# Attention, routed experts and PReLU feed-forward on one core: the router's chain of small VectorE steps rewritten

## The edit

- In the last batch's last pair, the gate sums of the first three batches are turned before `attend`, and VectorE forms their routing values (`early_values`) ahead of `split_pre` and `copy_xT`. ScalarE widens these 12 columns, and TensorE turns them in between `gate`, `turn_gates` of the last batch and `turn_x`. After the last pair only the 4 columns of the last batch are formed, widened by VectorE and turned. The last copy into `x_tok` goes from VectorE to ScalarE, and the last `split_pre` ahead of `copy_xT`.
- In `rank`, the sum of a digit is formed from the fourth pass on with weights already shifted (`by_digit`, a magic number of 2^23 added), so that its float word is the number to be combined with; `base` for the next pass is made beside the chain. The conversion into `bits` falls away in passes 3 to 7, and the chain has one combination a pass in place of two.
- In `fill`, the sums are read from PSUM without copies, and the matrix `upto` holds what `place` and `past_end` did: four steps fewer between the sums and the slots. `first_row`, `w1_idx` and `w2_idx` are made after the flags instead of before them. The 16 one-hot comparisons of 112x112 are two comparisons of 8 columns each.
- The gathers of token rows of rounds 0 and 1 signal tile by tile, and `turn_first` turns the first tile before it waits for the second.
- The constants at the start take more steps on VectorE.

```diff
+        MAGIC, WEIGHED = float(1 << 23), 3
...
-        GATES_BANK = [0] * (B - 1) + [1]
+        GATES_BANK = [0] * (B - 1) + [B - 1]
+
+        LATER = [JT * (B - 1), G // 2]
...
-        RANK_STEPS, FILL_STEPS = 52, 21
+        RANK_STEPS, FILL_STEPS = 48, 16
         ROUND_STEPS = RANK_STEPS + FILL_STEPS
-        THR_READ, SUM_READ, IDX_READ = RANK_STEPS + 1, RANK_STEPS + 12, ROUND_STEPS
+        THR_READ, SUM_READ, IDX_READ = RANK_STEPS + 2, RANK_STEPS + 9, ROUND_STEPS
...
                     pool.indirect_dma_start(out=x_sel[:, t, :], out_offset=None, in_=x_rows,
-                                            in_offset=at(tok_idx[:, r % IDX_RING, t:t + 1])).then_inc(x_gathered, 16)
+                                            in_offset=at(tok_idx[:, r % IDX_RING, t:t + 1])
+                                            ).then_inc(first_gathered[t] if r < 2 else x_gathered, 16)
 
...
                     gate(*at(i - 1))
                 if not last_batch or i + 1 < PAIRS:
                     score(*at(i + 1), 0)
+                if last_batch and i == PAIRS - 1:
+
+                    pe.wait_ge(probs_done, probs_of(pair(b, i), 1, 0))
+                    for early in range(B - 1):
+                        turn_gates(early)
 
                 attend(*at(i), range(0, JT - 1))
                 if not last_batch or i + 1 < PAIRS:
...
+            def turn_suit(r, tiles):
+
+                for g in tiles:
+                    if g in (0, LATER[r]):
+                        pe.wait_ge((suit_wide_act, suit_wide)[(g > 0) == (r == 0)], r + 1)
+                    last = pe.transpose(psum[:, g // JT, P * (g % JT):P * (g % JT) + P], wide[:, g], ident[0:P, 0:P])
+                    if g % JT == JT - 1:
+                        last.then_inc(suit_turned, 1)
 
             pe.wait_ge(const_done, 1)
             turn_qk(0, 0)
...
                     work_on(b, i, False, False)
             for i in range(1, PAIRS):
                 work_on(B - 1, i, False, True)
+
+            turn_suit(0, range(0, JT))
             gate(B - 1, PAIRS - 1)
-
-            pe.wait_ge(probs_done, probs_of(pair(B - 1, PAIRS - 1), 1, 1))
-            for b in range(B):
-                turn_gates(b)
+            turn_suit(0, range(JT, 2 * JT))
+            turn_gates(B - 1)
+            turn_suit(0, range(2 * JT, 3 * JT))
             turn_x(B - 1, PAIRS - 1)
+            turn_suit(0, range(3 * JT, G))
 
 
 
             pieces = [0]
             routed = [0]
 
...
             def turn_first(r):
 
-                pe.wait_ge(x_gathered, 16 * TILES * (r + 1))
-                for i in range(DC // 2):
-                    for t in range(TILES):
+                for t in range(TILES):
+                    pe.wait_ge(first_gathered[t], 16 * (r + 1))
+                    for i in range(DC // 2):
                         for c in range(2):
                             at = P * (TILES * c + t)
                             last = pe.transpose(psum[:, SEL_BANK[r] + i, at:at + P],
                                                 x_sel[:, t, 128 * (2 * i + c):128 * (2 * i + c) + 128], ident[0:P, 0:P])
-                    last.then_inc(first_turned, 1)
+                        if t == TILES - 1:
+                            last.then_inc(first_turned, 1)
 
             def spread_thr(r):
                 pe.wait_ge(thr_done, r + 1)
+                if r == 0:
+                    pe.wait_ge(x_copied, x_out(pair(B - 1, PAIRS - 1)))
                 pe.wait_ge(sel_split, pieces[0])
                 routed[0] = ROUND_STEPS * r + THR_READ
                 pe.matmul(rt_thr, ones_f[:], thr_rows[:], start=True, stop=True).then_inc(thr_spread, 1)
...
-            turn_suit(0)
             spread_thr(0)
             sum_flags(0)
             sum_idx(0)
-            turn_suit(1)
+            turn_suit(1, range(G))
             turn_first(0)
...
             def widen(r):
-                act.wait_ge(suit_done, r + 1)
-                act.copy(wide[:, G // 2:G].rearrange("p g (e k) -> p g e k", e=E),
-                         suit[:, :, G // 2:G].rearrange("p e g -> p g e").unsqueeze(3).to_broadcast([P, G // 2, E, DIGIT])
+                some = slice(0, LATER[0]) if r == 0 else slice(LATER[1], G)
+                act.wait_ge(early_suit if r == 0 else suit_done, 1 if r == 0 else r + 1)
+                act.copy(wide[:, some].rearrange("p g (e k) -> p g e k", e=E),
+                         suit[:, :, some].rearrange("p e g -> p g e").unsqueeze(3).to_broadcast([P, some.stop - some.start, E, DIGIT])
                          ).then_inc(suit_wide_act, 1)
 
             widen(0)
+            act.wait_ge(x_turned, X_TURNED0 + pair(B - 1, PAIRS - 1) + 1)
+            act.copy(x_tok[:, :, 128 * (PAIRS - 1):128 * PAIRS], TB[0:P, :].rearrange("p (j d) -> p j d", j=JT)
+                     ).then_inc(x_copied, 1)
...
             dve.wait_ge(const_step, 5)
+            for i, shift in enumerate(SHIFTS[WEIGHED:]):
+                dve.tensor_scalar(by_digit[:, i], same_expert[:], float(1 << shift), None, ALU.mult).then_inc(digit_step, 1)
+            dve.wait_ge(digit_step, len(SHIFTS) - WEIGHED)
+            for i in range(len(SHIFTS) - WEIGHED):
+                dve.tensor_scalar(by_digit[:, i, 0:32:DIGIT], same_expert[:, 0:32:DIGIT], MAGIC, None, ALU.mult).then_inc(digit_step, 1)
+            dve.wait_ge(digit_step, 2 * (len(SHIFTS) - WEIGHED))
             for i in range(2):
                 dve.memset(same_expert[:, DIGIT * i:DIGIT * i + 1], 0.0)
             dve.tensor_copy(place_f[:], place_i[:]).then_inc(const_step, 1)
             dve.wait_ge(const_step, 6)
+            dve.memset(magic_word[:], MAGIC)
+            dve.memset(step_bits[:, len(SHIFTS):], 0).then_inc(digit_step, 1)
             for i, shift in enumerate(SHIFTS[1:]):
-                dve.tensor_scalar(step_bits[:, i + 1:i + 2], place_f[:], float(1 << shift), None, ALU.mult)
+                dve.tensor_scalar(step_bits[:, i + 1:i + 2], place_f[:], float(1 << shift), None, ALU.mult).then_inc(digit_step, 1)
+
+            dve.wait_ge(digit_step, 2 * (len(SHIFTS) - WEIGHED) + len(SHIFTS))
+            dve.tensor_tensor(next_bits[:, 1:], step_bits[:, 1:len(SHIFTS)], step_bits[:, 2:], ALU.bitwise_xor).then_inc(digit_step, 1)
+            dve.wait_ge(digit_step, 2 * (len(SHIFTS) - WEIGHED) + len(SHIFTS) + 1)
+            dve.tensor_tensor(next_bits[:, WEIGHED:], next_bits[:, WEIGHED:],
+                              magic_word[:].bitcast(I32).to_broadcast([128, len(SHIFTS) - WEIGHED]), ALU.bitwise_xor)
 
 
             dve.tensor_scalar(place_f[:], place_f[:], 1.0, None, ALU.max).then_inc(const_step, 1)
...
             dve.tensor_scalar(ident[:], iota_f[:, I_DIFF:I_DIFF + 128], 0.0, None, ALU.is_equal)
-            dve.tensor_scalar(upto[:], iota_f[0:P, I_DIFF:I_DIFF + P], 0.0, None, ALU.is_ge)
+
+            dve.tensor_scalar(below_row, iota_f[0:P, I_DIFF:I_DIFF + P], 0.0, -1.0, ALU.is_ge, ALU.add).then_inc(upto_step, 1)
+            dve.tensor_scalar(own_row, iota_f[0:P, I_DIFF:I_DIFF + P], 0.0, -float(N), ALU.is_equal, ALU.mult).then_inc(upto_step, 1)
+            dve.wait_ge(upto_step, 2)
+            dve.tensor_tensor(upto[:], below_row, own_row, ALU.add)
             dve.memset(ones_f[:], 1.0)
             dve.memset(ones_b[:], 1.0)
...
                     last = dve.tensor_tensor(here, here, part, ALU.add)
                 last.then_inc(gate_added, 1)
 
+            def gate_logits(b0, b1):
+
+                dve.wait_ge(gates_turned, b1)
+                return dve.tensor_copy(logits[:].rearrange("p (b j) e -> p b j e", b=B)[:, b0:b1],
+                                       psum[0:P, GATES_BANK[b0], 128 * b0:128 * b1]
+                                       .rearrange("p (b j r) -> p b j r", j=JT, r=GATE_ROWS)[:, :, :, 0:E])
+
+            def suits(then, some):
+
+                n = some.stop - some.start
+                then(dve.tensor_reduce(best[:, some], logits[:, some], AX_X, ALU.max))
+                then(dve.tensor_scalar(best[:, some], best[:, some], FLOOR, None, ALU.max))
+                then(dve.tensor_tensor(beaten[:, some], logits[:, some], best[:, some].unsqueeze(2).to_broadcast([P, n, E]), ALU.is_lt))
+                return dve.scalar_tensor_tensor(out=suit[:, :, some].rearrange("p e g -> p g e"), in0=beaten[:, some], scalar=NOT_BEST,
+                                                in1=logits[:, some], op0=ALU.mult, op1=ALU.add)
+
+            early = [0]
+
+            def early_values():
+
+                def then(ins):
+                    ins.then_inc(early_step, 1)
+                    early[0] += 1
+                    dve.wait_ge(early_step, early[0])
+
+                then(gate_logits(0, B - 1))
+                suits(then, slice(0, LATER[0])).then_inc(early_suit, 1)
+
             def split_pre(b, hp):
...
+                if last_batch and i == PAIRS - 1:
+                    early_values()
+                    split_pre(b, i)
                 copy_xT(*at(i))
```

(109 more changed lines are left out.)

## The computation

```python
def _attn_ref(q, k, v):                      # (4, 12, 448, 64)
    scale = 1.0 / np.sqrt(q.shape[-1])
    scores = scale * np.matmul(q, k.transpose(0, 1, 3, 2)) - np.log(q.shape[2])
    return np.matmul(1.0 / (1.0 + np.exp(-scores)), v)

def _moe_ref(x, w_gate, w1, w2):             # x (1792, 768), 8 experts, w1 768 x 1024, w2 1024 x 768
    N, E = x.shape[0], w_gate.shape[1]
    cap = N // E                             # 224
    flat = (x @ w_gate).flatten()
    assigned, counts = -np.ones(N), np.zeros(E)
    for idx in np.argsort(-flat):            # best pair of token and expert first
        tok, e = idx // E, idx % E
        if assigned[tok] >= 0 or counts[e] >= cap:
            continue
        assigned[tok] = e
        counts[e] += 1
    for e in range(E):
        mask = assigned == e
        out[mask] = np.maximum(x[mask] @ w1[e], 0.0) @ w2[e]
    return out

def _moe2_ref(x, w_in, w_out, alpha):        # d_ff 2048
    h = x @ w_in
    return (np.maximum(h, 0.0) + alpha * np.minimum(h, 0.0)) @ w_out
```

## Where the time went without the edit

| what | value |
|---|---|
| median of 3 executions | 1068.9 us (1068.49 to 1069.94) |
| the profiled execution: time, span of the core | 1074.37 us, 1072.7 us |
| PE busy | 978.1 us, 91% of the span |
| DVE busy | 588.4 us, 55% |
| ACT busy | 393.0 us, 37% |
| chain that ended last | PE 83%, DVE 10%, ACT 2%, DMA 1% |
| `hits` (L1348), 49 passes over values in SBUF | 101.6 us, 2074 ns each |
| PEclk, mean | 0.964 of full speed |

### One profiled run, no edit

How to read it: one execution, slowest core, us unless ns; L and a number is a source line. 1 busy time by engine, 2 the same in 40 slices (tenths; PEclk the granted TensorE clock), 3 DMA queues, 4 the chain that set the end, 5 groups by cost and what they waited for, 6 DMA issues and landing times.

```text
span 1072.7 us, 16546 instructions
## 1 busy us (share of the span) xinstructions
PE 978.1 (91%) x6340; PEld 841.6 (78%) x6340; DVE 588.4 (55%) x1454; ACT 393.0 (37%) x628; POOL 185.5 (17%) x202
## 2 busy tenths in 40 slices
PE   5999999806969999799999999999999999999994
PEld 3555555406969898699989998998899999989993
DVE  2344444597765836966954586497539637211110
ACT  4676777401042123346312224542222355122212
POOL 0010110105150010233301014350100325100001
PEclk9999999956979999999999999999999999999997
DMA  9799997317379586847777855679685446966501
GB/s 213 204 260 270 275 264 228 135 35 236 103 206 363 191 221 181 285 128 223 265 280 235 239 177 130 190 222 368 208 241 195 151 129 188 375 231 220 177 1 51
DMA packets 121476, 222.32 MB, mean 207 GB/s; under 512 B 51424, under 2 KB 69216, under 8 KB 121408
## 3 DMA queue, kind: packets, MB, share of 16 engines
q1 hardware_dynamic: 88064, 120.34, 35.7%
q0 software_dynamic: 21280, 91.59, 27.4%
q10 hardware_dynamic: 12064, 9.47, 3.4%
HBM read 184.84 MB, written 36.52 MB: 206 GB/s over the span
## 4 chain that ended last, share of the span: by engine, by line
PE 83%; DVE 10%; ACT 2%; DMA 1%; issue 1%; POOL 0%; SPq 0%; ACTq 0%; DVEq 0%; POOLq 0%
PE psum L886 19%; PE psum L874 19%; PE psum L821 11%; PE psum L851 11%; PE psum L633 7%; PE psum L617 7%; DVE hits L1348 4%; PE psum L816 2%; PE psum L601 2%; PE psum L846 2%; PE psum L644 1%; DVE unit L1243 1%; DMA stage<-x_rows,tok_idx 1%; PE psum L768 1%; PE psum L652 1%
## 5 line engine op out<-in xcount | busy, mean ns | idle before, releaser
L886 PE MATMUL psum<-g_high,unit 128*128 128x448 f32 x768 | 231.7, 369 | 6.4 <-DVE g_low L1271 6.2
L874 PE MATMUL psum<-y_high,unit 128*128 128x448 f32 x768 | 231.5, 369 | 4.6 <-ACT below L1021 4.3
L886 PEld LDWEIGHTS psum<-g_high,unit 128*128 128x128 f32 x768 | 144.3, 188 | 21.8 <-DVE g_low L1271 9.9
L874 PEld LDWEIGHTS psum<-y_high,unit 128*128 128x128 f32 x768 | 144.3, 188 | 18.8 <-ACT below L1021 5.8
L874 PE MATMUL psum<-y_low,unit 128*128 128x448 f32 x384 | 140.5, 366 | 0.0
L886 PE MATMUL psum<-g_low,unit 128*128 128x448 f32 x384 | 140.5, 366 | 0.0
L1243 DVE TENSOR_TENSOR unit<-raw,unit 128x768 fp32r<-128x768 f32 (+1 forms) x106 | 109.3, 1060 | 39.7 <-ACT unit L994 39.2
L1020 ACT ACTIVATE above<-psum 128x448 f32<-128x448 f32 x64 | 35.0, 546 | 246.2 <-PE psum L874 246.2
L821 PE MATMUL psum<-x_high,unit 128*128 128x224 f32 x672 | 119.8, 280 | 2.9 <-DVE unit L1243 2.9
L1266 DVE SCALAR_TENSOR_TENSOR below<-below,neg_alpha,above 128x448 f32<-128x448 f32 x64 | 43.8, 684 | 138.1 <-ACT below L1021 137.7
L851 PE MATMUL psum<-h_high,unit 128*128 128x224 f32 x672 | 117.2, 278 | 2.5 <-issue 2.5
(11 more groups left out here) (159 smaller groups left out, 1278.7 us busy)
## 6 DMA issues: line engine op xcount, KB each, us to landing
unit<-ffn_parts SPq DMA_DIRECT2D x120, 768.0 KB, 6.4
ffn_parts<-pre_parts POOLq DMA_DIRECT2D x24, 768.0 KB, 5.7
ffn_parts<-unit SPq DMA_DIRECT2D x8, 768.0 KB, 5.5
q_in<-in_q_dram SPq DMA_DIRECT2D x24, 224.0 KB, 3.9
k_in<-in_k_dram SPq DMA_DIRECT2D x24, 224.0 KB, 5.9
v_in<-in_v_dram SPq DMA_DIRECT2D x24, 224.0 KB, 6.2
x_rows<-x_tok POOLq DMA_DIRECT2D x8, 672.0 KB, 5.5
rank_in<-suit_flat POOLq DMA_DIRECT2D x6, 896.0 KB, 14.2
```

The source lines that it names most:

```text
L874: last = pe.matmul(psum[:, IN_BANK, 0:PAIR], w, y[:, c, :], start=(c == 0 and i == 0), stop=(c == DC - 1 and i == 2))
L886: last = pe.matmul(psum[:, OUT_BANK + d, 0:PAIR], w, g[:, m % 2, :], start=(m == 0 and i == 0), stop=(m == FC - 1 and i == 2))
```

## Forecast, written ahead of the run

Where the change acts, VectorE's dependent steps were taken as the bound, TensorE mostly idling at clock 0.50. The terms -6.5 + 0.6 - 1.2 - 1.5 + 1.0 = -7.6 us gave 1061.3 us, range 1057.0 to 1066.0.

## Timing with the edit

The edit saved 1.3% of the run time.

The changed kernel took 1057.34 us (median of 4 executions, 1056.94 to 1058.9), the kernel before 1069.42 us beside it: a ratio of 0.9873, interval 0.9855 to 0.9892, or 12.1 us less by the medians and 13.6 by the ratio. The gain forecast was 7.6 us.

The account below looks back on a forecast made before the run.

Parts of the forecast that it names:

- rounds 2 to 7: Later routing rounds, otherwise beside TensorE: thresholds and flags that TensorE waited for come sooner, about 1.5 us gained.
- The rest of the change: All outside the later rounds: 6.5 us gained in round 0, 0.6 lost after it, 1.2 gained in round 1, 1.0 lost at start.
- The chain of round 0: VectorE's dependent steps from the last gate sum to the token rows, TensorE mostly idle: together 6.5 us gained.
- From attention's end to the first pass: Round 0: 4 columns instead of 16 and a dropped copy and split cut 5.3 us to about 3.3, 2.0 gained.
- the eight passes: Round 0's rank passes: each removed step worth 0.19 us, `base` beside the chain costing 0.08, 1.5 us gained.
- from the thresholds to the token indices: Round 0's fill: thresholds' copy 0.2 us, row indices 0.4, four steps after the sums 0.9, wide comparisons 0.6, all gained.
- turning tile 0 while tile 1 lands: Token rows at round 0's end: turning the first tile early hides half of 2.50 us, 1.2 us gained.
- weight gathers nearer to the token gathers: Round 0's fill: weight gathers issued closer before the token gathers give back 0.3 us.
- Round 1: Before expert 1: TensorE's 5.3 us wait for token rows shortens by 1.2 us.
- The start: Longer constants, an estimated 1.9 us of VectorE steps before TensorE's first instruction, partly absorbed: 1.0 us lost.
- The clock after round 0: Products that now come before the clock has risen take back 0.6 us.
- The chance of a loss: Slower, chance 0.03: costlier broadcast comparisons and crowded VectorE and DMA queues delay splits and gathers every round, about 1072 us.

## Review

### Why the forecast fell short

**The main cause of the gain is in rounds 2 to 7, and that is the step that failed.** The prediction held that these rounds run beside TensorE's work and gave them 1.5 us, for thresholds and flags that come sooner. With their passes and fill alone put back as they were, the changed kernel took 0.9954 of the old time instead of 0.9873 and, timed again, 0.9888: they carry some 7 to 8.7 us of the 12 to 13.6.

Before, TensorE waited 12.4 us after 300 us for four things that VectorE's routing delays or stands close to: the thresholds and flags of the routing (3.7 us), `g_low` (6.2), the low part of the feed-forward layer's activations, which VectorE splits off between two passes, and the second product sets of the experts (2.5). The forecast was right for the first two, which fell by 1.5 us, and put the others at nothing. They fell by 3.2 us, to 4.1 and 1.4. All four together were 7.7 us in the changed kernel and back at 12.5 with the old rounds.

The clearest place is in the first feed-forward layer, where rounds 2 and 3 are found: from 425 to 455 us VectorE was busy 28.6 of 30 us, with passes and splits back to back, and TensorE was busy 25.3 us. It waited 1.68 and 1.66 us for `g_low`, 0.94 for the thresholds and, across the end of the stretch, 1.51 for the flags. In the changed kernel the same four waits are 1.22, 0.91, 0.58 and 0.81 us, 2.3 us less, and the whole layer takes 130.0 us instead of 133.5. Over the whole span VectorE is busy only 55%, which hides such a stretch.

The waits are not all of it. With the old rounds put back, the trace's stage after expert 1 was 7.9 us longer, 5.0 of it idle time of TensorE, 1.6 a stretch at half clock that the kernel before also has and the one with only the longer start does not, and 1.3 matmuls that stood a little further apart. The same kernel's traces differ by as much (118.3 and 120.5 us for the last feed-forward layer), so whether these 2.9 us belong to the old rounds stays open.

**Most of what rounds 2 to 7 gained is the passes.** With only the passes of rounds 2 to 7 put back, the kernel took 0.9933 of the old time, and its stage after expert 1 was 4.5 us longer in the trace. A pass is one chain that VectorE finishes before it turns to the split behind it, so the steps it sheds, 0.31 us a pass, shorten the wait for the split.

**The rest of the change** was forecast to gain 6.1 us net. With the old rounds 2 to 7 the kernel was 4.9 us faster than before (3.0 to 7.0), so that sum was near, with one miss inside it. Its parts below are read from traces; only the longer start and the order of the row indices were timed by themselves.

**The chain of round 0: right step by step on VectorE, wrong at its end.** From attention's end to the first pass 2.28 us were saved (forecast 2.0), in the eight passes 1.61 (1.5), from the thresholds to the token indices 2.40 (2.1; the comparisons fell from 2.67 to 2.09 us). The end failed: a further 1.2 us was forecast from turning tile 0 while tile 1 lands, less 0.3 for weight gathers nearer to the token gathers. Instead the token gather was issued 1.37 us after its indices (before, 1.04), landed and let the transposes start 7.46 us later (before, 5.72), both tiles at once, and the tile split gave nothing. So 2.1 of the 6.3 us saved were given back, and the stage gained 4.1. GpSimd issues four weight gathers ahead of the token gathers, in order, and their indices now come after the flags. With the indices put back ahead of the flags the kernel took 0.9879 and 0.9886 of the old time beside 0.9873 and 0.9888: no difference that can be told. In traces the wait from the first token gather's issue to the transposes was 6.8 to 7.5 us with the indices behind the flags and 4.9 to 6.6 with them ahead, four of each. Whether it is this order that makes the gather slower stays open.

**Round 1: right.** The forecast was that the tile-wise signal shortens the way to expert 1's first product by 1.2 us; it went from 10.71 to 9.35 us, the wait for tokens from 5.3 to 2.72 and 1.41, with half the transposes between the two. No run has this signal as its only change.

**The start: in line with the timed runs, though the profiled run showed the opposite.** The forecast was 1.0 us lost to the longer constants. In the two traces TensorE's first scores came 1.0 us later (12.97 against 11.96), and yet the end of attention 0.93 us earlier. The longer start alone, timed, cost 1.2 us (-0.2 to 2.7), which is not clear of nothing. The 1.9 us between the forecast and the trace lie within the chance of when TensorE's clock rises: in seven traces with the longer start the first attended pair was copied at 29.8 to 29.9 us in four and at 31.6 to 32.1 in three; in the one with the old start, at 30.8.

**The clock after round 0** was forecast to cost 0.6 us. Expert 0's first set of products did lengthen by that, from 18.72 to 19.28 us. Over its first 4.9 us the granted clock was 0.82 on average, where it had been 0.92. But the second set lost a wait for flags of 0.65 us, and expert 0's products as a whole came out even (39.01 and 38.86 us).

**The chance of a loss** was priced by wide comparisons slower per element: they took 2.09 us for what 16 narrow ones did in 2.67, so it was not met.

**The end of the span** was forecast to stay, and became 1.1 us shorter, in every trace with the changed rounds 0 and 1. Why stays open.

### What to carry to other kernels

Before a chain is called hidden, print the busy time of the engine that runs it by short stretches: 55% over the span held 30 us at 95%, and there two passes shortened by 0.62 us together took 0.46 and 0.75 us off the two long waits of TensorE behind them. Go through the list of waits name by name: here the two that were counted fell as forecast, and the two that were left out fell by twice as much. Where one engine interleaves a long dependent chain with short work that others wait for, the length of the chain's uninterrupted piece is what they wait for. And judge a stage of some microseconds by more than one trace, or by timed runs: the same kernel's traces lay 2 us apart in two places.

### What the runs showed of the hardware

- Dependent VectorE steps on one column come 0.19 us apart; `base`, which nothing waited for, held the next pass back by only 0.08 us. The Trainium skill, in "VectorE: DVE Perf Modes", section "Rules for kernel authors", advises for chained operations to reduce their number rather than their semaphores. This trace agrees as far as the removed steps go, 0.19 us each.
- When the clock rises after the start differs between executions of the same order of work: pairs of 448-column score matmuls stood 0.20 us apart in one trace and 0.37 in another at the same place. The granted clock column reads 1.00 in both (22 to 26 us), and it is the spacing of the matmuls that tells the level. The Trainium skill, in "TensorE: Matmul & The Clock Gate", section "What's actually happening", says that the number of slow matmuls at the start varies from run to run; these traces agree, with 29.8 to 32.1 us for the first attended pair.
- In round 0, the token gathers let their reader start 4.9 to 7.5 us after the first one's issue, over eight traces, with four weight gathers ahead of them each time: 6.8 to 7.5 us where they were issued 0.30 us behind the last of these, 4.9 to 6.6 where GpSimd had stood idle 1.3 us or more in between.
- The six traces with the changed routing of rounds 0 and 1 end 17.9 to 18.2 us after the last product, the two without it 19.1 to 19.2. Nothing in the runs explains this 1.1 us.
